# The first expert's weight split moved from GpSimd to VectorE, and the next expert's split one slot later

### What does this kernel compute?

```python
x = attention(r, k, v, w, u)              # linear attention with a decaying state: 4 x 8 heads x 768 x 48
logits = x @ w_gate + modality_bias[modality_id]            # 8 experts
e_idx = argmax(logits, axis=1)
gate_w = softmax(logits)[arange(N), e_idx]
for e in range(8):                                          # mixture of experts, one expert per token
    mask = e_idx == e
    if not mask.any():
        continue
    y[mask] = gate_w[mask, None] * (maximum(x[mask] @ w1[e], 0) @ w2[e])   # w1: 384x1024, w2: 1024x384
h = maximum(maximum(y @ m1, y @ m2), y @ m3)                # 384x768 each
out = h @ w_out                                             # 768x384
```

### What was edited?

The low parts of all six pieces of the first expert's weights leave GpSimd. VectorE makes those of w1 behind the token lists and those of w2 behind the gates. ScalarE makes the high parts of the first expert's w2 behind x_hi(0, 0). The subtraction that feeds the exponential (`ls`) stands behind the building of the one-hot tables. The split of the second expert's w1, which had its own place ahead of the slots, is now done by the table like the others. T_GO marks the second slot of an expert (the first, if it has only one) where it marked the first.

```diff
--- before.py
+++ after.py
@@ -565,20 +565,11 @@
                     in_offset=bass.IndirectOffsetOnAxis(ap=idx_now[:, par:par + 1], axis=0)
                 ).then_inc(gathered[par], 16)
 
-            def first_lo(pieces):
-
-                for q in pieces:
-                    raw, hi, lo = expert_piece(q, slice(0, 1))
-                    pool.wait_ge(w_hi, q + 1)
-                    pool.tensor_tensor(lo, raw, hi.bitcast(F32), ALU.subtract).then_inc(w_split, 1)
-
-            first_lo(range(PIECES - 1))
             pool.wait_ge(idx_ready, 1)
             for c in range(2):
                 pool.wait_ge(x_stored[c], 16 * NT // 2)
             gather(0, 0)
             gather(1, 1)
-            first_lo(range(PIECES - 1, PIECES))
             pool.wait_ge(tab_ready, 1)
             pool.wait_ge(xtr_done, 1)
             gather(2, 0)
@@ -780,15 +771,12 @@
             split_hi(range(W1_PIECES), 0, slice(0, 1))
             act.wait_ge(ls_ready, 1)
             act.activation(ex, ls, ACT.Exp).then_inc(ex_ready, 1)
+            x_hi(0, 0)
             split_hi(range(W1_PIECES, PIECES), 0, slice(0, 1))
-            x_hi(0, 0)
-            act.wait_ge(turns_ready, 1)
-            n_experts = act.value_load(turn_tab[0:1, E:E + 1], min_val=1, max_val=E)
-            with act.If(n_experts > 1):
-                split_hi(range(W1_PIECES), 1, slice(1, 2))
             relu(0)
             x_hi(1, 1)
             act.wait_ge(tab_ready, 1)
+            split_w1(0)
             act.wait_ge(gate_ready, 1)
             act.dma_start(gate_dram.rearrange("(p t) o -> p (t o)", p=P), gate[:, :]).then_inc(gate_stored, 16)
 
@@ -1028,7 +1016,6 @@
             for n in range(2):
                 dve.tensor_tensor(onehot[:, :, n, :], eq, first.unsqueeze(2).to_broadcast([P, NT, E]),
                                   ALU.is_equal).then_inc(onehot_ready, 1)
-            dve.tensor_tensor(ls, logits, mxb, ALU.subtract).then_inc(ls_ready, 1)
             dve.wait_ge(onehot_ready, 2)
 
             dve.wait_ge(start_ready, 1)
@@ -1096,6 +1083,7 @@
                                   ab_f[:, 1, t:t + CB].unsqueeze(2).to_broadcast([P, CB, P]),
                                   ALU.is_equal).then_inc(ob_ready, 1)
 
+            dve.tensor_tensor(ls, logits, mxb, ALU.subtract).then_inc(ls_ready, 1)
             dve.wait_ge(perm_done, 1)
             link(dve.tensor_scalar(idxf[:, 0, :], ps[:, PA, 0:NIDX], -1.0, None, ALU.add))
             link(dve.scalar_tensor_tensor(out=idxf[:, 1, :], in0=ps[:, PA, NIDX:2 * NIDX], scalar=float(P),
@@ -1123,6 +1111,7 @@
                     split_lo(range(W1_PIECES), seg + 1, bass.ds(other, 1))
 
 
+            split_lo(range(W1_PIECES), 0, slice(0, 1))
             js = iota_s.unsqueeze(2).to_broadcast([P, NIDX, E])
             nonb = nonempty.unsqueeze(1).to_broadcast([P, NIDX, E])
             link(dve.scalar_tensor_tensor(out=idxf[:, 2, :], in0=idxf[:, 0, :], scalar=float(NT),
@@ -1134,7 +1123,9 @@
             link(dve.tensor_reduce(slotf[:, 0, :], cmps, AX_X, ALU.add))
             link(dve.tensor_scalar(slotf[:, 0, :], slotf[:, 0, :], lastseg, None, ALU.min))
             x_lo(0, 0)
-            link(dve.tensor_tensor(cmps, js, t_ex.unsqueeze(1).to_broadcast([P, NIDX, E]), ALU.is_equal))
+            link(dve.scalar_tensor_tensor(out=slotf[:, 3, 0:E], in0=t_end, scalar=-2.0, in1=t_ex, op0=ALU.add, op1=ALU.is_ge))
+            link(dve.tensor_tensor(slotf[:, 3, 0:E], slotf[:, 3, 0:E], t_ex, ALU.add))
+            link(dve.tensor_tensor(cmps, js, slotf[:, 3, 0:E].unsqueeze(1).to_broadcast([P, NIDX, E]), ALU.is_equal))
             link(dve.tensor_tensor(cmps, cmps, nonb, ALU.mult))
             link(dve.tensor_reduce(slotf[:, 2, :], cmps, AX_X, ALU.add))
             link(dve.tensor_copy(tab[:, T_SEG, :], slotf[:, 0, :]))
@@ -1155,14 +1146,10 @@
             link(dve.tensor_reduce(den, ex, AX_X, ALU.add))
             link(dve.tensor_scalar(den, den, 1e-9, None, ALU.add))
             dve.reciprocal(gate[:, :], den).then_inc(gate_ready, 1)
-            dve.wait_ge(w_split, PIECES)
-            dve.wait_ge(turns_ready, 1)
-            n_experts = dve.value_load(turn_tab[0:1, E:E + 1], min_val=1, max_val=E)
-            with dve.If(n_experts > 1):
-                split_lo(range(W1_PIECES), 1, slice(1, 2))
+            split_lo(range(W1_PIECES, PIECES), 0, slice(0, 1))
             x_lo(1, 1)
-
             dve.wait_ge(tab_ready, 1)
+            split_w1(0)
 
             def turned_lo(j):
                 for n in range(2):
```

### What does the profiler show before the change?

One profiled execution on the slowest core, in us unless ns is written; L12 is line 12 of the kernel. 1 busy time (PEld: TensorE's weight loads), 2 busy tenths in 40 slices (PEclk: granted clock), 3 DMA queues, 4 the chain that ended last, 5 costly groups with the idle time before them and its releaser, 6 DMA issues.

```text
span 749.3 us, 14984 instructions
## 1 busy us (share of the span) xinstructions
PE 673.0 (90%) x4632; PEld 586.1 (78%) x4633; DVE 294.2 (39%) x556; ACT 238.9 (32%) x525; POOL 288.2 (38%) x401
## 2 busy tenths in 40 slices
PE   1879999019999999999999799999999999999994
PEld 1758887017999999899999688988988988889883
DVE  7888997976333333633332123122032022131110
ACT  2746774305233333533332122122121121221210
POOL 8775781624222222233244043233233342342322
PEclk9989999558999999999999799999999999999998
DMA  7997992526222222623221001011010110101001
GB/s 179 259 263 215 296 287 111 180 77 204 70 64 63 63 63 63 209 64 85 65 64 54 13 11 32 28 37 32 33 33 22 42 32 11 47 26 32 22 0 43
DMA packets 31410, 65.44 MB, mean 87 GB/s; under 512 B 8544, under 2 KB 19936, under 8 KB 31360
## 3 DMA queue, kind: packets, MB, share of 16 engines
q1 hardware_dynamic: 16896, 36.04, 16.8%
q0 software_dynamic: 5824, 15.37, 6.9%
q10 hardware_dynamic: 8640, 13.40, 5.5%
HBM read 48.64 MB, written 16.15 MB: 86 GB/s over the span
## 4 chain that ended last, share of the span: by engine, by line
PE 83%; DVE 6%; DMA 3%; issue 3%; POOL 3%; ACT 0%; ACTq 0%; DVEq 0%; POOLq 0%
PE ps L1380 68%; PE ps L1266 3%; PE ps L1408 3%; PE ps L1296 3%; DMA x_rows<-y_sb 3%; PE ps L1306 1%; PE ps L1371 1%; PE ps L1291 1%; PE ps L1427 1%; PE ps L1276 1%; PE ps L1326 1%; PE ps L1313 1%; DVE aT L938 1%; DVE totp L1044 1%; POOL rkT L506 0%
## 5 line engine op out<-in xcount | busy, mean ns | idle before, releaser
L1226 DVE TENSOR_TENSOR max<-ps,max 128x512 f32<-128x512 f32 x36 | 24.9, 692 | 179.1 <-PE ps L1380 179.1
L675 POOL TENSOR_TENSOR h2l<-max,h2h 128x512 fp32r<-128x512 f32 x36 | 46.6, 1294 | 104.0 <-ACT h2h L856 103.9
L1380 PE MATMUL ps<-w2h,hTh 128*128 x208 | 71.4, 343 | 2.9 <-DVE hTl L1170 2.9
L1380 PE MATMUL ps<-w2h,hTl 128*128 x208 | 71.0, 341 | 0.0
L1380 PE MATMUL ps<-w2l,hTh 128*128 x208 | 70.8, 340 | 0.0
L799 ACT ACTIVATE hTh<-ps 128x512 fp32r<-128x512 f32 x52 | 28.3, 596 | 124.7 <-PE ps L1408 78.0
L1380 PE MATMUL ps<-w1h,xTh 128*128 (+1 forms) x156 | 64.9, 416 | 2.6 <-ACT xTh L756 2.4
L1380 PE MATMUL ps<-y0h,minw_hi 128*128 128x512 f32 x162 | 65.0, 401 | 0.0
L1380 PE MATMUL ps<-y0h,minw_lo 128*128 128x512 f32 x162 | 64.2, 396 | 0.0
L1380 PE MATMUL ps<-y1h,minw_hi 128*128 128x512 f32 x162 | 63.9, 394 | 0.0
L1380 PE MATMUL ps<-y0l,minw_hi 128*128 128x512 f32 x162 | 63.3, 391 | 0.0
(11 more groups left out here) (216 smaller groups left out, 1404.9 us busy)
## 6 DMA issues: line engine op xcount, KB each, us to landing
rkv_sb<-in_rkv SPq DMA_DIRECT2D x24, 576.0 KB, 6.4
rkT<-in_rk_turned SPq DMA_DIRECT2D x48, 192.0 KB, 4.5
y_rows<-y_sb ACTq DMA_DIRECT2D x25, 192.5 KB, 2.5
x_rows<-y_sb ACTq DMA_DIRECT2D x24, 192.0 KB, 5.2
stage<-in_w SPq DMA_DIRECT2D x9, 512.0 KB, 4.2
stage<-in_w SPq DMA_DIRECT2D x6, 576.0 KB, 4.0
m_raw<-in_m_in ACTq DMA_DIRECT2D x9, 384.0 KB, 3.6
y_rows<-masks SPq DMA_DIRECT2D x8, 192.5 KB, 4.7
```

Of the source, the lines that this page charges most:

```text
L675: pool.tensor_tensor(h2l[:, f, :], max2[:, f % 2, :], h2h[:, f, :].bitcast(F32), ALU.subtract).then_inc(h2lo, 1)
L1226: dve.tensor_tensor(max1[:, f % 2, :], ps[:, MB + 3 * (f % 2) + 1, :], max0[:, f % 2, :], ALU.max).then_inc(m1_done, 1)
L1380: last = pe.matmul(out_ap, a(k), b(k), start=(k == 0 and n == 0), stop=(k == chunks - 1 and n == 2))
```

### How long did it take before?

| | before |
|---|---|
| time, median of 3 runs | 748.55 us (747.82 to 749.18) |
| the profiled execution: its own time | 751.15 us |
| the profiled execution: span | 749.3 us |
| TensorE busy | 673.0 us, 90% |
| VectorE busy | 294.2 us, 39% |
| ScalarE busy | 238.9 us, 32% |
| GpSimd busy | 288.2 us, 38% |

### What happened to the run time?

New time over old: 0.9947, so faster.

| | before | after |
|---|---|---|
| time, median of 20 runs each, taken in turn | 750.30 us (746.04 to 753.47) | 746.09 us (742.01 to 748.61) |
| ratio after/before | | 0.9947, 95% interval 0.9930 to 0.9964 |
| the profiled execution: its own time, span | 751.15, 749.3 us | 744.46, 742.6 us |
| GpSimd busy | 288.2 us | 280.4 us |
| VectorE busy | 294.2 us | 288.8 us |

The kernel became faster by 0.53%, about 4.0 us. The forecast was 7.5 us less (741.1, range 738.5 to 744.0): the direction held, the size did not.

A forecast was written before the change was run, and what follows sets the result against it. The prediction took VectorE's chain of small routing steps as the bound: token lists about 9 us earlier, less 1.5 us given back, about 7.5 us gained, so 741.1 us, range 738.5 to 744.0.

The forecast's parts named there:

- What bounds the kernel: Between attention and slots: VectorE's chain of small routing steps sets the time, and what it gains should reach the end.
- Why the steps were slow: In the routing: GpSimd making low parts and VectorE's small operations hinder each other; nine operations take 13.6 us, not 3.1.
- The gain at the token lists: At the end of the routing: the token lists should be ready about 9 us earlier.
- The nine operations: VectorE's routing: two one-hot operations, exponential's subtraction, five scan sums, one on 128x24; 3.1 us in place of 13.6.
- the wait for TensorE's counts: In the routing: moving the exponential's subtraction exposes a wait it had covered, some 1.5 us.
- What is given back: Behind the token lists: slower index copy and gather issue, and later w2 loads meeting the gather, together 1 to 2 us.
- GpSimd's slower copy of the index: Behind the token lists: GpSimd's index copy may be slowed to 1.12 us by VectorE's first w1 low parts.
- the w2 loads that now meet the first gather of token rows: On the DMA engines: later w2 loads meet the gather; priced with index copy and gather issue at 1 to 2 us.
- the second slot moves with the first: At the second slot's start: w2's three subtractions replace those for the second expert's w1, so it moves with the first's.
- the later split of the third expert: In the expert slots: the prediction named the second expert's split, moving into slots where VectorE has room; worth about nothing.
- The way to end slower: Second slot and first slot's outputs wait over 9 us for late w2 pieces, giving about 750.5 us; chance of slower 0.03.

### Why was the prediction right in direction and wrong in size?

**What bounds the kernel: right.** The claim was that VectorE's chain of small routing steps sets the start of the expert slots, and that what it gains reaches the end. With GpSimd's subtractions taken out of the old kernel (a plain copy by ScalarE in place of the low parts) the second slot started 9.9 us earlier and the kernel took 740.6 us against 750.3, 8.6 us less by the ratio.

**Why the steps were slow: right.** The claim was that GpSimd's subtractions and VectorE's small operations hinder each other. Two one-hot operations took 4.42 us while GpSimd subtracted, and 0.63 after; five sums of the scan 4.23 and 1.93; one operation on 128x24 2.46 and 0.18. The small operation with 2.46 us ran from 145.79 to 148.25 us, beside GpSimd's second subtraction for w2 (on 128x1152, 2.7 us, ended at 148.22): a wait for the rest of one whole instruction. The prediction named only the three subtractions for w1 (2.4 us each); they ended at 141.0, and it was the two for w2 that stretched the last of the five sums and this operation. The Trainium skill, in "SBUF — State Buffer", section "Who interferes with whom", has VectorE and GpSimd share a pair of ports under an exclusive lock: a VectorE instruction with two inputs in SBUF contends with a GpSimd instruction that reads SBUF, and in a two-port mode of VectorE the engine that issues first keeps the pair for the whole instruction while the other is fully blocked. The trace agrees, with 2.46 us beside 0.18. ScalarE's copies ran beside the one-hot operations in both kernels and stretched nothing after.

**The gain at the token lists, about 9 us: right.** It was 9.76 us. The nine operations took 10.5 us less, as forecast, and the wait for TensorE's counts that this exposed was 0.95 us where 1.5 had been put.

**What is given back, 1.5 us: this step failed.** The prediction named GpSimd's slower copy of the index and the w2 loads that now meet the first gather of token rows, and put both at 1 to 2 us. In the first profile of the change it is this much, station by station:

- the index copy on GpSimd beside VectorE's subtraction: 0.92 us, with the 1.12 us that was foreseen;
- the first gather: 6.92 us in place of 3.49, so 3.43 us. Here lies the miss. The w2 loads were seen, their weight was not, and the eight stores that fill unused output rows, behind them in the same queue, were not seen at all. With the stores issued early and the w2 loads behind the gather it took 3.22 us again, with VectorE's subtractions in their place; with only the stores moved, 5.87. So of the 3.7 us between 6.92 and 3.22 the loads cost 2.65 and the stores 1.05, each from one profile;
- from the first tile's low part to the second slot's products: 12.07 us in place of 10.53, so 1.54. The prediction said that the second slot moves with the first, since one block of VectorE's subtractions takes another's place. But the path changed: these subtractions were no longer last. Two other paths ended within 0.2 us of each other. One goes through the first slot's products, which took 6.95 us and not 5.98, as 12 of the 18 ran at half clock (0.63 us each, not 0.39) against 7 before. The other is the gather for the third slot, issued only once the tables are ready, which took 5.35 us. In the first profile of the change the gather ended last, by the 0.2 us; in a second profile of it the products did. So the third gather alone cost little here. With the first gather freed of the bulk transfers it did hold the second slot back, and holding the second expert's loads back until it had landed cut it from 5.15 to 3.90 us and started that slot 1.0 us earlier. Why more products ran at half clock is open;
- the later split of the third expert, foreseen as worth about nothing: about 1 us (1.62 to 1.86 us over the usual slots in five profiles, 0.48 to 0.91 in the three with the earlier place). The cause of these short stops stays open.

The first three add to 5.9 us, which is what the profile shows at the second slot (it starts 3.87 us earlier, not 9.76), and with the fourth to about 7: of 9.76 us some 3 remain, where 4.0 (2.7 to 5.3 by the interval) were measured and 7.5 forecast. A second profile of the same kernel lost another 3.0 us in slots 1 and 2, as the gather of the gates took 6.86 us beside the second expert's loads.

**The main cause of the measured outcome.** Taking GpSimd's subtractions away from beside VectorE brings the token lists 9.76 us forward; more than half is lost, most of it because those subtractions had also let the first w2 loads and the filling stores go out during the routing, when no gather was waiting. Now VectorE lets them go just ahead of the gathers, and from the first gather's issue to its landing the DMA engines were 92% busy, against 19% before; that gather took 6.92 us in place of 3.49. With the bulk transfers kept away from the first and third gathers the second slot started 5.0 us earlier than with the change, and the time fell to 741.93 us, ratio 0.9882 (0.9850 to 0.9915) against 0.9947 (0.9930 to 0.9964) for the change, and as far as with the subtractions left out (0.9885). Of the 9.76 us, 0.9 are then missing at the second slot, about what the slower index copy costs.

**The way to end slower**, w2 pieces that hold up the second slot and the outputs of the first for over 9 us, did not come: w2's low parts were done at 168.96 us, 4 us before the second slot's products began. Single executions of one kernel spread over 6 us and more; the attention alone ended at 131.4 to 136.3 us in eight profiles, though no kernel touched it. So one pair of profiles (6.7 us apart) says less than the 20 runs of each (4.0).

### What carries over to other kernels?

An operation that hands back a buffer is also the start signal of the next transfer. Before moving it, list what waits for its semaphore, all that stands behind in the same in-order queue, and which small transfer on the critical path will then share the DMA engines; price that transfer by its time under load, not alone. And where small VectorE operations of one size differ sevenfold in time (2.49 and 0.36 us on 128x192), look at what GpSimd does beside them: that difference was worth 9.8 us here.

### What did the runs show of the hardware?

- A gather of 128 rows of 1.5 KB (192 KB) took 3.2 to 3.5 us from its issue to its landing with the DMA engines at most 20% busy, its own transfer included, 5.9 us behind 1.5 MB of loads, and 6.6 to 7.0 us when 1.5 MB of loads stood ahead of it and stores of the same size came beside it. The Trainium skill, in "DMA: Bandwidth & Descriptors", section "Queues, rings and completion order", says that each DMA engine goes round between the queues that have work, packet by packet. The trace agrees in so far as the gather landed at 159.29 us, with the stores still being issued until 160.1, at about twice its time alone; no run here tells this rule from plain order of issue.
- VectorE's subtractions for w2 (128x1152) beside a gather's issue stretched GpSimd's issuing instruction to 1.91 or 1.92 us in six profiles, against 0.97 alone. Beside those for w1 (128x1024) it took 1.22 us, no more than the 1.35 of the first gather before the change, and with the bulk transfers out of its way that gather landed in 3.22 us.
- Waiting for the other engine counts as busy in the profile: VectorE made six more subtractions after the change (6.9 us) and showed 5.4 us less.
